# An attention, routed-expert and dense chain in one kernel: weight hand-over and ScalarE's order around the last expert block

## What was changed

The turn of the first block moves ahead of the gate sums, with fewer filler transposes, and the gate sums go to another PSUM bank. The marks of a token's lane are made in three instructions of four tiles in place of twelve. ScalarE may overwrite an up-projection weight chunk once the last block that uses it has turned the next block's rows; the down-projection chunks still wait for that block's end. The last two w_in remainders move from VectorE to GpSimd. Four w_out chunks are copied before the dense stage's first x copies, and the other four after the exponentials of steps 0 to 3, with their remainders in two pieces each. The turned tiles go to steps 10, 12 and 14 in place of 12, 13 and 14.

```diff
-        TURN_AT = FC2 - 4
+        TURN_AT = FC2 - 6
+        def turned_at(n, f):
+            at = f - TURN_AT
+            return at // 2 if n + 1 < NTILE and at >= 0 and at % 2 == 0 else None
...
         def pool_chunks(q):
-            return CHUNKS if q in (0, E + 1) else CHUNKS - 2
+            return CHUNKS if q in (0, E, E + 1) else CHUNKS - 2
         def chunks_before(q):
+            if isinstance(q, int) and q == E + 1:
+                return 2 * CHUNKS + (E - 1) * (CHUNKS - 2)
             return CHUNKS + (q - 1) * (CHUNKS - 2)
...
-            def low_chunk(q, par, c):
+            def low_chunk(q, par, c, pieces=1):
                 pool.wait_ge(w_hi_done, (q - 1) * CHUNKS + c + 1)
-                nc.gpsimd.tensor_tensor(w_lo[par][:, c, :], stage[:, c % STAGES, :],
-                                        w_hi[par][:, c, :].bitcast(F32), ALU.subtract).then_inc(w_ready, 1)
+                for i in range(pieces):
+                    cols = slice(i * CHUNK // pieces, (i + 1) * CHUNK // pieces)
+                    ins = nc.gpsimd.tensor_tensor(w_lo[par][:, c, cols], stage[:, c % STAGES, cols],
+                                                  w_hi[par][:, c, cols].bitcast(F32), ALU.subtract)
+                ins.then_inc(w_ready, 1)
...
-            low_chunk(E + 1, 1, 0)
-            low_chunk(E + 1, 1, 1)
+            for c in range(KC):
+                low_chunk(E + 1, 1, c)
             for s in range(STEPS):
-                if s + 2 < CHUNKS:
-                    low_chunk(E + 1, 1, s + 2)
+                if s + KC < CHUNKS:
+                    low_chunk(E + 1, 1, s + KC, 2)
...
-                elif c < STAGES - 2:
+                elif c < STAGES - 2 or (isinstance(q, int) and q == E + 1):
                     act.wait_ge(w_ready, chunks_before(q - 1) + (c + STAGES + 1))
...
-                    if c == 0 and not (isinstance(q, int) and q < 2):
+                    if c in (0, KC) and not (isinstance(q, int) and q < 2):
                         done = act.value_load(table[0:1, bass.ds(q - 1, 1)], min_val=1, max_val=BLOCKS - 2)
-                        act.wait_ge(y_done, done)
+                        if c == 0:
+                            act.wait_ge(x_turned, done + 1)
+                        else:
+                            act.wait_ge(y_done, done)
...
+            EARLY = KC
...
+            high(E + 1, 1, w_out, None, range(EARLY))
             total = act.value_load(table[0:1, E:E + 1], min_val=1, max_val=BLOCKS - 2)
...
             for a in range(TT):
                 x2_high(0, a)
-            high(E + 1, 1, w_out, None, range(2))
...
             for s in range(STEPS):
                 n, f = s // FC2, s % FC2
-                if n == 0 and f + 2 < CHUNKS:
-                    high(E + 1, 1, w_out, None, (f + 2,))
...
-                if n + 1 < NTILE and 0 <= f - TURN_AT < TT:
-                    x2_high(n + 1, f - TURN_AT)
+                if turned_at(n, f) is not None:
+                    x2_high(n + 1, turned_at(n, f))
...
                 nc.scalar.activation(t_seed[s % 2][:], t_seed[s % 2][:], ACT.Exp, scale=-1.0).then_inc(seed_made, 1)
+                if s + EARLY < CHUNKS:
+                    high(E + 1, 1, w_out, None, (s + EARLY,))
...
-            for tt in range(NTT):
-                nc.vector.tensor_scalar(at_lane[:, tt, :], iota_p[:], lane[:, tt:tt + 1], None,
+            for tt in range(0, NTT, 4):
+                nc.vector.tensor_tensor(at_lane[:, tt:tt + 4, :], mid(iota_p[:], 4), last(lane[:, tt:tt + 4], P),
                                         ALU.is_equal).then_inc(lane_done, 1)
...
             for a in range(TT):
                 x2_low(0, a)
-            next_low(1, E // 2 - 1)
...
-            keep_busy(22, ps_s[:, 1, :])
-            pe.wait_ge(gate_ready, 1)
-            for tt in range(NTT):
-                ins = nc.tensor.matmul(ps_s[:, 1, 0:2 * COLS], at_lane[:, tt, :],
...
-            ins.then_inc(gate_full, 1)
+            keep_busy(16, ps_s[:, 1, :])
...
+            turn_block(1)
+            pe.wait_ge(gate_ready, 1)
+            for tt in range(NTT):
+                ins = nc.tensor.matmul(ps_w[1][:, 1, 0:2 * COLS], at_lane[:, tt, :],
...
+            ins.then_inc(gate_full, 1)
...
-            keep_busy(8, ps_s[:, 0, :])
-            turn_block(1)
-            keep_busy(14, ps_s[:, 0, :])
+            keep_busy(4, ps_s[:, 0, :])
             over_blocks(pe, block_pe)
...
-                if s == CHUNK // P:
-                    pe.wait_ge(w_ready_v, 2 * E + 2)
```

More of the change, by code:

```diff
@@ L1069, in _ @@
             nc.vector.tensor_scalar_max(early[:], early_f[:], float(E)).then_inc(rows_ready, 1)
-            dve.wait_ge(gate_full, 1)
-            step(nc.vector.tensor_copy(slot_gate[:], ps_s[:, 1, 0:COLS]))
-            step(nc.vector.tensor_tensor(slot_gate[:], ps_s[:, 1, COLS:2 * COLS], slot_gate[:], ALU.add))
             def split_psum(hi, lo, ps, chain_value, done):
@@ L1118, in _ @@
             split_x(1, 1)
+            dve.wait_ge(gate_full, 1)
+            step(nc.vector.tensor_copy(slot_gate[:], ps_w[1][:, 1, 0:COLS]))
+            step(nc.vector.tensor_tensor(slot_gate[:], ps_w[1][:, 1, COLS:2 * COLS], slot_gate[:], ALU.add))
             dve.sem_inc(w_ready_v, 2)
@@ L1175, in _ @@
                     gated(s - 2)
-                if n + 1 < NTILE and 0 <= f - TURN_AT < TT:
-                    x2_low(n + 1, f - TURN_AT)
+                if turned_at(n, f) is not None:
+                    x2_low(n + 1, turned_at(n, f))
                 dve.wait_ge(u_exp, s + 1)
@@ L1418, in _ @@
             for tt in range(NTT):
-                pe.wait_ge(lane_done, tt + 2)
+                pe.wait_ge(lane_done, tt // 4 + 2)
                 ins = nc.tensor.matmul(ps_s[:, 0, 0:COLS], at_lane[:, tt, :], tok_in[:, tt, :],
@@ L1422, in _ @@
             ins.then_inc(tok_full, 1)
-            keep_busy(22, ps_s[:, 1, :])
-            pe.wait_ge(gate_ready, 1)
-            for tt in range(NTT):
-                ins = nc.tensor.matmul(ps_s[:, 1, 0:2 * COLS], at_lane[:, tt, :],
-                                       gate_in[:, tt, :, :].rearrange("p a c -> p (a c)"),
-                                       start=(tt == 0), stop=(tt == NTT - 1))
-            ins.then_inc(gate_full, 1)
+            keep_busy(16, ps_s[:, 1, :])
             def turn_block(count):
@@ L1441, in turn_block @@
                 ins.then_inc(x_turned, 1)
+            turn_block(1)
+            pe.wait_ge(gate_ready, 1)
+            for tt in range(NTT):
+                ins = nc.tensor.matmul(ps_w[1][:, 1, 0:2 * COLS], at_lane[:, tt, :],
+                                       gate_in[:, tt, :, :].rearrange("p a c -> p (a c)"),
+                                       start=(tt == 0), stop=(tt == NTT - 1))
+            ins.then_inc(gate_full, 1)
             def up(par, a, chunks):
@@ L1552, in _ @@
                 up2(s)
-                if n + 1 < NTILE and 0 <= f - TURN_AT < TT:
-                    turn_tile(n + 1, f - TURN_AT)
+                if turned_at(n, f) is not None:
+                    turn_tile(n + 1, turned_at(n, f))
                 if s >= LAG:
```

## What the kernel has to compute

```python
# q, k, v: (2, 8, 768, 64); x below: 1536 tokens of 512
attn_out = softmax(masked scores) @ v            # mask: q and k share the nearest centroid
x = attn_out, heads side by side                 # (1536, 512)
# routed experts: 8 experts, w1 (512, 1024), w2 (1024, 512)
logits = x @ w_gate
expert_idx = argmax(logits, axis=1)
gate_w = softmax(logits)[arange(N), expert_idx]
for e in range(8):
    mask = expert_idx == e
    out[mask] = gate_w[mask, None] * (maximum(x[mask] @ w1[e], 0) @ w2[e])
# dense stage: w_in (512, 2048), w_out (2048, 512)
h = out @ w_in
g = h * tanh(softplus(h))
return g @ w_out
```

## The kernel as it stood

| what | value |
|---|---|
| median of 3 runs | 861.71 us (859.85 to 861.94) |
| profiled execution | 860.22 us, span 858.2 us |
| PE busy (matmul) | 809.0 us, 94% |
| DVE busy | 581.8 us, 68% |
| ACT busy | 334.3 us, 39% |
| POOL busy | 359.5 us, 42% |
| w_lo<-stage,w_hi on POOL (L587) | x56, mean 2429 ns |
| w_hi<-stage on ACT (L740) | x72, mean 1048 ns |
| load of a w_out chunk, issue to landing | 4.4 us |
| gather of xb rows, issue to landing | 3.3 / 3.5 / 4.3 us (min, median, max) |
| mean granted TensorE clock | 0.985 |

### One profiled run, no edit

How to read it: one execution, slowest core, us unless ns; L and a number is a source line. 1 busy time by engine, 2 the same in 40 slices (tenths; PEclk the granted TensorE clock), 3 DMA queues, 4 the chain that set the end, 5 groups by cost and what they waited for, 6 DMA issues and landing times. The chain is left out here.

```text
span 858.2 us, 12286 instructions
## 1 busy us (share of the span) xinstructions
PE 809.0 (94%) x4247; PEld 659.2 (77%) x4248; DVE 581.8 (68%) x1076; ACT 334.3 (39%) x499; POOL 359.5 (42%) x281
## 2 busy tenths in 40 slices
PE   5999999999999999997999999868899999999995
PEld 5877777777767768876788888767788988988994
DVE  5776776778776626545665555559888778778774
ACT  1233433334333331232433233055555554555552
POOL 2444455556540003875744566056212322322323
PEclk9999999999999999998999999989999999999998
DMA  6223443234320006776766677260000000000000
GB/s 175 78 55 83 132 120 98 80 99 122 94 52 14 19 1 188 256 226 208 263 200 214 200 232 223 95 233 26 0 2 1 37 2 1 37 1 1 37 2 37
DMA packets 51423, 84.60 MB, mean 99 GB/s; under 512 B 17008, under 2 KB 23152, under 8 KB 51376
## 3 DMA queue, kind: packets, MB, share of 16 engines
q1 hardware_dynamic: 33200, 37.26, 15.0%
q10 hardware_dynamic: 15696, 38.61, 14.0%
q0 software_dynamic: 2480, 8.13, 2.9%
HBM read 59.59 MB, written 10.49 MB: 82 GB/s over the span
## 5 line engine op out<-in xcount | busy, mean ns | idle before, releaser
L587 POOL TENSOR_TENSOR w_lo<-stage,w_hi 128x1024 fp32r<-128x1024 f32 x56 | 134.4, 2429 | 83.2 <-ACT w_hi L740 79.4
L639 POOL TENSOR_TENSOR g_lo<-t_g,g_hi 128x384 fp32r<-128x384 f32 x64 | 65.3, 1020 | 191.0 <-ACT g_hi L783 191.0
L1229 PE MATMUL ps_o<-probs,v 128*65 128x384 f32 x384 | 140.7, 489 | 0.0
L740 ACT CAST w_hi<-stage 128x1024 fp32r<-128x1024 f32 x72 | 74.9, 1048 | 151.7 <-POOL w_lo L587 84.2
L691 ACT ACTIVATE probs<-ps_s 128x768 f32<-128x768 f32 x96 | 77.8, 810 | 128.8 <-PE ps_s L1218 128.8
L894 DVE TENSOR_REDUCE row_max<-ps_w 128x1 f32<-128x768 f32 x92 | 86.6, 954 | 46.1 <-PE ps_w L1276 45.7
L1515 PE MATMUL ps_in<-x_hi,w_hi 128*128 128x384 f32 x256 | 87.2, 341 | 9.8 <-DVE t_w L1146 7.5
L1515 PE MATMUL ps_in<-x_lo,w_hi 128*128 128x384 f32 x256 | 86.7, 339 | 0.0
L1515 PE MATMUL ps_in<-x_hi,w_lo 128*128 128x384 f32 x256 | 86.4, 338 | 0.0
L1532 PE MATMUL ps_acc<-w_hi,g_hi 128*128 128x512 f32 x192 | 77.6, 404 | 5.6 <-ACT g_hi L783 4.0
L1229 PEld LDWEIGHTS ps_o<-probs,v 128*65 128x65 f32 x384 | 50.3, 137 | 38.9 <-issue 35.9
(11 more groups left out here) (216 smaller groups left out, 1741.5 us busy)
## 6 DMA issues: line engine op xcount, KB each, us to landing
stage<-in_moe_w_dram ACTq DMA_DIRECT2D x56, 512.0 KB, 4.1
zkq<-in_kq_dram SPq DMA_DIRECT2D x16, 384.0 KB, 3.2
q<-k SPq DMA_DIRECT2D x32, 192.0 KB, 3.4
x_in<-xb SPq DMA_DIRECT2D x17, 256.0 KB, 4.2
y_rows<-y_sb SPq DMA_DIRECT2D x16, 256.5 KB, 2.9
stage<-in_moe_w_dram SPq DMA_DIRECT2D x8, 512.0 KB, 4.6
stage<-in_moe_w_in_dram ACTq DMA_DIRECT2D x8, 512.0 KB, 4.8
stage<-in_moe_w_out_dram ACTq DMA_DIRECT2D x8, 512.0 KB, 4.4
```

The costliest lines, as they stand in the source:

```text
L587: nc.gpsimd.tensor_tensor(w_lo[par][:, c, :], stage[:, c % STAGES, :], w_hi[par][:, c, :].bitcast(F32), ALU.subtract).then_inc(w_ready, 1)
L639: nc.gpsimd.tensor_tensor(g_lo[s % 2][:], t_g[:], g_hi[s % 2][:].bitcast(F32), ALU.subtract).then_inc(g_ready, 1)
L740: nc.scalar.copy(w_hi[par][:, c, :], stage[:, c % STAGES, :]).then_inc(w_hi_done, 1)
L1229: ins = nc.tensor.matmul(ps_o[0:D + 1, a, 0:HALF], v1[h % 3][:, j, 0:D + 1], probs[j % 2][:, a * HALF:(a + 1) * HALF], start=(j == 0), sto ...
```

## Forecast, written ahead of the run

TensorE was taken to set the pace, losing time only where another engine holds it: first expert block, hand-over, turned tiles. 861.7 - 1.8 - 4.5 - 2.5 = 852.9 us; predicted 853.0 us, range 848.5 to 858.5.

## Measured

Change in run time: -1.6%.

The changed kernel takes 847.32 us (median of 4 runs, 847.06 to 849.69) against 860.78 us for the kernel before in the same comparison (4 runs, 855.97 to 861.94): 0.984 of it, 95% interval 0.9804 to 0.9877. That is 13.5 us, where 8.7 were forecast.

What follows compares the result with a forecast made beforehand.

Steps and rivals of the forecast that it cites:

- the hand-over's term: Hand-over to the dense stage: with weight copies gone from before the exponential, fifth up-projection at 569 to 570 us; 4.5 us saved.
- the first block's term: First expert block: gathered rows turned near 337.6 us and matmuls near 340.3 instead of 342.12; 1.8 us saved.
- VectorE row of 2.37 us: Hand-over, VectorE's step before the 7.52 us stall: read as a 2.37 us wait behind GpSimd.
- A little less contention behind it: Dense stage behind the hand-over: slightly less contention, counted inside the 4.5 us sum without its own size.
- half-clock matmuls: Behind the hand-over stall: matmuls of 0.69 and 0.52 us against 0.34 should mostly go; 1 us.
- Turned tiles: Dense stage: turned tiles spread over every other step lose most of their 3.7 us of waiting; 2.5 us saved.
- I expect the weight chain of experts 2 and 3 to move along with it: Expert loop: the weight chain of experts 2 and 3 moves earlier with the first block's 1.8 us gain.
- Weights given up earlier inside the expert loop: Expert loop: earlier release gives nothing, since the copy waits for VectorE's remainders, not the block's end.
- The other side: Hand-over: four early copies hold x copies several microseconds, TensorE idles, its clock falls; 863 us; slower given 0.03.

## Afterwards

### Why the prediction was right in its direction and wrong in its size

The prediction was 853.0 us, in a range from 848.5 to 858.5, and faster; the kernel takes 847.32 us. It was a sum of three terms: 1.8 us at the first expert block, 4.5 us at the hand-over to the dense stage and 2.5 us at the turned tiles. In the traces they are about 0, 9.7 and 2.2 us; what these do not explain of the 13.5 us lies within the spread of the timed runs. The step that failed is the hand-over's term, in its cause and in its size; the first block's term, which brought nothing, hid a part of it.

**Main cause.** The gain is in the dense stage, 12.3 us of it between its first matmul and the end. TensorE's stall in front of the fifth up projection fell from 7.52 to 2.28 us, and the slow matmuls behind it went. The stall came from late loads: VectorE made the last two remainders of w_in only behind the first remainders of x, the next chunks of w_out could not be loaded into those staging buffers before that, and ScalarE's third weight copy, with the first exponential behind it, waited for such a load. With these two remainders moved to GpSimd as the only change to the kernel before, the fifth up projection started 10.34 us after the first instead of 16.08, and 11.97 us with VectorE given as much other work in their place. Alone, though, that part left only 2.4 us at the end of the dense stage, and 4.2 with the other work. The early copies and the new order on ScalarE keep the gain: with both undone and all else as changed the dense stage took 4.0 us longer (292.90 against 288.89). With the turned tiles put back it lost 2.2 us from their first step on. These parts do not have to add up to 12.3 us, and what they do for each other was not taken apart.

**Hand-over, 4.5 us forecast, 9.7 measured** (8.9 up to the eleventh up projection, before any tile is turned, and 1.2 that the turned tiles gained without being moved, less 0.4 by which the dense stage starts later behind the last expert block). The forecast put the fifth up projection at 569 to 570 us, 3 to 4 us earlier, and it started at 569.86. That is luck: attention took 1.89 us longer in the profiled execution, and counted from its end the fifth up projection came 5.1 us earlier. The reason given was wrong: it named the weight copies and the table load ahead of the exponential in ScalarE's order, and with that old order put back the fifth up projection still started 10.38 us after the first. The profile before had a wait of 1.91 us on the load just ahead of the third copy; it was not followed back to VectorE. The forecast also read a VectorE row of 2.37 us as a wait behind GpSimd; it is the whole instruction, which takes 0.56 us elsewhere, so the wait in it is about 1.8 us.

The size failed in what follows the stall, too. "A little less contention behind it" was put inside 4.5 us; the fifth step itself gave another 1.4 us as the half-clock matmuls went (1 us forecast), and the five steps behind it 2.2 us. The clock's share is hardly a gain of its own: with TensorE's old order at the first block and the same hand-over, the matmuls of that step fell back to 0.52 us, the next step began 1.5 us later than in the changed kernel, and five steps on only 0.2 us of that was left. What did count in these steps is how many weight chunks are still to be copied and given remainders within them. With two chunks early instead of four, six fell there instead of four, and the dense stage took 2.3 us more: about 1.1 us for each chunk, copy included, which the forecast could have looked for behind VectorE's row of 2.18 us, against 0.55 in a step without a pass.

What that row shows, a VectorE instruction that ends 0.4 us after GpSimd's pass, is as the Trainium skill has it in "SBUF — State Buffer", section "SBUF: two separate sides": VectorE instructions with two SBUF inputs and GpSimd instructions that read SBUF take a shared pair of ports in turn, each for its whole length. The traces agree: the activation's `t_inv`, with two SBUF inputs, took 2.17 us under a pass and 0.55 without, while `x_lo`, the remainder of x, with one input in PSUM, took 0.68 to 0.69 us with passes beside it in the changed kernel.

**Turned tiles, 2.5 us forecast, 2.2 measured.** The mechanism was right: the waits for the turned tiles went, and with the old positions in the changed kernel they returned with 2.5 us in all, and the dense stage took 2.2 us more from the first turned tile on. Cut by position alone, the stretch from there to the end gained 3.4 us against the kernel before; the other 1.2 us belong to the hand-over, for they came with the old positions too.

**First block, 1.8 us forecast, nothing measured.** Two steps failed. The turn did run earlier, 11.24 us after the router's count of tokens (the end of attention) instead of 13.63, but the matmuls did not follow by as much (14.94 us instead of 16.27): TensorE had waited 2.17 us for the gathered rows, the first matmuls ran at 0.63 us instead of 0.40, with a granted clock of 0.50 from 341.9 to 346.0 us, and the first block ended at 29.40 us instead of 29.14. With this order, three of four profiles have a wait of 2.2 to 2.3 us and slow matmuls, and their first block ended at 28.06 to 29.60 us; in the fourth the wait was 0.88 us, the matmuls ran at full speed and the block ended at 26.71 us. The second step is "I expect the weight chain of experts 2 and 3 to move along with it". Where the block did end early it was mostly for nothing: from 26.87 us, with TensorE's old order, 1.2 of 2.3 us were left at the sixth block and at the end, and from 26.71 us none (228.44 us at the last block, against 227.58 in the kernel before). The third and fourth experts' weights come through a chain of gathers, loads, copies and remainders, and the first gather started only 0.2 us earlier after the router's count. VectorE's own two remainders are links of it, as at the hand-over: at the fourth block ScalarE's copy had waited 11.41 us for them, and TensorE's longest wait, 4.64 us, was for VectorE's step behind the next two. Which link takes back an early start was not tried.

**Weights given up earlier inside the expert loop** were forecast to give nothing. The trace agrees, 227.30 against 227.58 us from the router's count to the last block, but this part was not undone alone, and kernels that share it spread from 226.35 to 228.44 us, so that less than 2 us would not show.

**The other side**, x copies held by the four early weight copies, happened in small: the dense stage started 3.97 us after the last expert result instead of 3.55. Four pairs of copy and remainder were to run under the last block; the fourth copy waited 1.31 us for a GpSimd pass and began at 555.35 us, when the block's result was already being written, and the x copy began only behind it (556.30 us).

### What to carry to other kernels

When an in-order engine waits in front of a copy, follow the wait to the load and from there to whoever held the buffer: here the two remainders that held it were on an engine that came to them late, and the fix was to move them to one that stood idle for 26 us. A stall that is removed frees work to run under the next steps, so price what that work costs there, and move it out as well, or a part of the gain may be given back. An earlier start of a stage is worth little while the next wait in it belongs to another engine's chain. And what a part of a change is worth is read by undoing that part: cut by position, the turned tiles seemed to give 3.4 us, undone they were worth 2.2.

### What the runs showed of the hardware that was not expected

Two VectorE subtractions of 128x1024 with both inputs in SBUF took 4.56 us beside GpSimd's passes, where two with the same shape took 2.35 us in the kernel before, without a pass beside them; three GpSimd passes took 9.06 us with these subtractions beside them and 7.47 without. Cut in two pieces, a GpSimd remainder still held VectorE twice in a step (`t_inv` 1.07 us and `t_g` 1.48 us, against 0.55 and 0.56): 1.4 us instead of the 1.6 of one piece.

The length of a wait on TensorE did not tell the clock behind it. At the first block a wait of 2.17 us stood ahead of matmuls of 0.63 us (granted clock 0.50 from 341.9 to 346.0 us). At the fifth up projection of the dense stage a wait of 2.28 us was followed by matmuls of 0.45 and 0.34 us in the changed kernel, and one of 2.22 us, in the run with the first block's order put back, by 0.45, 0.34 and from the seventh matmul on 0.52 us.

In the three profiles with the token marks in twelve instructions, the 22 fillers behind the token sums took 4.18 to 4.29 us (granted clock 0.58 from 333.2 to 337.0 us in the kernel before); with the marks in three instructions and TensorE's old order they took 2.62 us. The marks were not tried alone, so whether they are the reason stays open.
